# Scaling q of the two prologue units on GpSimd instead of VectorE

**Profile.** The page is one execution under the profiler, slowest core; times in us unless marked ns, Lnnn a source line. Parts: engine busy times, 40 slices in busy tenths (PEclk is TensorE's granted clock), DMA queues, the critical chain, the costliest instruction groups (busy, mean ns, idle before and its releaser), DMA issues.

```text
span 890.5 us, 14420 instructions
## 1 busy us (share of the span) xinstructions
PE 881.7 (99%) x5820; PEld 743.8 (84%) x5820; DVE 456.7 (51%) x619; ACT 289.1 (32%) x539; POOL 303.1 (34%) x267
## 2 busy tenths in 40 slices
PE   8999999999999999999999999999999999999998
PEld 7899988888888888888888888888888888888887
DVE  8988766656575756652255533333333333333332
ACT  4533232223223222222354432332332332323232
POOL 5433232322322323222243343252343253343322
PEclk9999999999999999999999999999999999999999
DMA  9621212031111202001023000100100100100101
GB/s 302 216 84 42 84 53 87 1 88 34 52 45 43 87 1 86 2 25 48 27 93 100 18 1 1 36 0 1 36 1 0 36 1 1 36 1 1 36 1 35
DMA packets 32018, 41.04 MB, mean 46 GB/s; under 512 B 2128, under 2 KB 22096, under 8 KB 31952
## 3 DMA queue, kind: packets, MB, share of 16 engines
q1 hardware_dynamic: 31440, 39.88, 14.7%
q10 hardware_dynamic: 512, 0.25, 0.1%
HBM read 35.40 MB, written 4.72 MB: 45 GB/s over the span
## 4 chain that ended last, share of the span: by engine, by line
PE 91%; issue 5%; POOL 3%; DVE 0%; ACT 0%; POOLq 0%; DVEq 0%
PE y_ps L847 14%; PE y_ps L848 14%; PE y_ps L849 14%; PE h_ps L847 10%; PE h_ps L849 10%; PE h_ps L848 10%; PE a_ps L786 3%; PE a_ps L848 3%; PE a_ps L849 3%; PE a_ps L847 3%; POOL g_lo L396 2%; PE t_ps L848 1%; PE t_ps L849 1%; PE t_ps L847 1%; PE t_ps L772 1%
## 5 line engine op out<-in xcount | busy, mean ns | idle before, releaser
L396 POOL TENSOR_TENSOR g_lo<-g,g_hi 128x512 fp32r<-128x512 f32 (+1 forms) x208 | 255.9, 1230 | 570.5 <-ACT g_hi L488 570.5
L847 PE MATMUL y_ps<-g_lo,w_hi 128*128 128x512 f32 (+1 forms) x622 | 232.5, 374 | 2.4 <-POOL g_lo L396 2.3
L848 PE MATMUL y_ps<-g_hi,w_hi 128*128 128x512 f32 (+1 forms) x622 | 231.7, 373 | 0.0
L849 PE MATMUL y_ps<-g_hi,w_lo 128*128 128x512 f32 (+1 forms) x622 | 231.7, 373 | 0.0
L481 ACT ACTIVATE g<-h_ps 128x512 f32<-128x512 f32 (+1 forms) x151 | 83.4, 552 | 364.0 <-PE h_ps L849 354.4
L660 DVE SCALAR_TENSOR_TENSOR g<-g 128x512 f32<-128x512 f32 x96 | 66.4, 692 | 227.6 <-ACT g L481 227.6
L847 PE MATMUL h_ps<-x_lo,w_hi 128*128 128x512 f32 (+1 forms) x453 | 169.5, 374 | 0.8 <-DVE g L653 0.5
L849 PE MATMUL h_ps<-x_hi,w_lo 128*128 128x512 f32 (+1 forms) x453 | 166.2, 367 | 0.0
L848 PE MATMUL h_ps<-x_hi,w_hi 128*128 128x512 f32 (+1 forms) x453 | 166.1, 367 | 0.0
L653 DVE SCALAR_TENSOR_TENSOR g<-g,slopes,h_ps 128x512 f32<-128x512 f32 (+1 forms) x112 | 74.9, 668 | 131.4 <-ACT g L481 130.5
L847 PEld LDWEIGHTS y_ps<-g_lo,w_hi 128*128 128x128 f32 x622 | 117.0, 188 | 24.5 <-issue 3.0
(11 more groups left out here) (102 smaller groups left out, 790.9 us busy)
## 6 DMA issues: line engine op xcount, KB each, us to landing
qk_sb<-qk SPq DMA_DIRECT2D x24, 448.0 KB, 5.1
v_sb<-v SPq DMA_DIRECT2D x24, 256.0 KB, 3.3
y_all<-w SPq DMA_DIRECT2D x16, 384.0 KB, 10.1
alpha_sb<-decays SPq DMA_DIRECT2D x23, 224.0 KB, 3.5
y<-y_all SPq DMA_DIRECT2D x17, 256.0 KB, 2.5
qk_sb<-w SPq DMA_DIRECT2D x8, 384.0 KB, 3.0
alpha_sb<-w SPq DMA_DIRECT2D x4, 384.0 KB, 3.2
att<-w SPq DMA_DIRECT2D x4, 384.0 KB, 2.9
```

Of the source, the lines that this page charges most:

```text
L396: nc.gpsimd.tensor_tensor(g_lo[:, s % G_RING, 0:w_], g32[:, s % G32_RING, 0:w_], g_hi[:, s % G_RING, 0:w_].bitcast(F32), ALU.subtract).the ...
L847: nc.tensor.matmul(out_, wh, lo, start=start, stop=False)
L848: nc.tensor.matmul(out_, wh, hi, start=False, stop=False)
L849: last = nc.tensor.matmul(out_, wl, hi, start=False, stop=stop)
```

**Starting point.**

| | before |
|---|---|
| time, median of 3 runs (lowest to highest) | 891.89 us (891.89 to 892.11) |
| the profiled execution: its time / its span | 892.18 us / 890.5 us |
| TensorE busy | 881.7 us (99%) |
| VectorE busy | 456.7 us (51%) |
| GpSimd busy | 303.1 us (34%) |
| VectorE busy from 4 to 12 us | 7.58 of 8 us |
| GpSimd busy from 4 to 12 us | 0.38 of 8 us |
| VectorE busy from 20 to 50 us | 29.53 of 30 us |
| TensorE busy from 20 to 40 us | 18.07 of 20 us |
| mean of a GpSimd subtraction, 208 of them, 512 or 256 columns | 1.23 us |

**Computes.**

```python
for t in range(S):
    state = alpha[:, :, t, :, None] * state + np.einsum('bhd,bhe->bhde', k[:, :, t], v[:, :, t])
    y[:, :, t] = np.einsum('bhd,bhde->bhe', q[:, :, t], state)
...
h = x @ w_in                                            # first layer
g = np.maximum(h, 0.0) + alpha * np.minimum(h, 0.0)
x = g @ w_out
...
h = x @ w_in                                            # second layer
g = np.where(h >= 1, h, np.where(h <= -1, 0.0, (h + 1) ** 2 / 4))
y = g @ w_out
```

**Patch.** GpSimd scales q of units 0 and 1, right after it has copied the last column of that unit's product. VectorE leaves q out for these two units and goes on from k to the next product. Nothing else differs; later units are as before.

```diff
-            keep_last(0)
-            keep_last(1)
+            def scale_q(u):
+                pool.wait_ge(qk_loaded[u], 16)
+                q = qk_of(u)[0:ROWS, 0]
+                nc.gpsimd.tensor_tensor(q, q, by_pair(prod[0:ROWS])[:, :, 1:SEG], ALU.mult).then_inc(q_scaled, 1)
+
+            for u in range(2):
+                keep_last(u)
+                scale_q(u)
 
             pool.wait_ge(q_scaled, 2)
             split_in(0)
...
                 k = qk_of(u)[0:ROWS, 1]
                 nc.vector.tensor_tensor(k, k, by_pair(inv[0:ROWS])[:, :, 1:SEG], ALU.mult).then_inc(k_scaled, 1)
+                if u < 2:
+                    return
                 q = qk_of(u)[0:ROWS, 0]
                 dve.wait_ge(first_half_done, 1)
                 nc.vector.tensor_tensor(q, q, by_pair(prod[0:ROWS])[:, :, 1:SEG], ALU.mult).then_inc(q_scaled, 1)
```

**Estimate beforehand.** The prediction took a VectorE chain in the first 13 us (product, inverse, k, q per unit, then TensorE's scores) as the bound. Two units at +0.6 us each gave +1.2 us: 893.1 us, between 891.3 and 894.3.

**Outcome.** New time over old: 1.0025, so close to no change.

The changed kernel takes 893.74 us (median of 7 runs, 893.48 to 894.96) against 891.94 us (7 runs, 891.89 to 892.11). By the medians it is slower by 1.80 us, a ratio of 1.0020; over all runs the ratio is 1.0025, 95% interval 1.0016 to 1.0034.

The account below looks back on a forecast made before the run.

Parts of the forecast that it names:

- the two engines would shut each other out: Prologue: GpSimd's new q contends with VectorE's inverse scan (1.23 us) and k, and they go one after another.
- The price of q on GpSimd: Prologue, units 0 and 1: one q taken as 1.3 us on GpSimd, where VectorE took 0.69 us.
- each unit would lose 0.6 us, in any order, and both would count: Prologue: second product waits for unit 0's q, scores for unit 1's; 2 x 0.6 = +1.2 us, or +0.14%.
- the three in a row: Each prologue unit: inverse scan, k and GpSimd's q one after another in any order, +0.6 us per unit.
- its rival: Prologue: q hides under scan and k, saving 0.69 us before the second product; 891.2 us; no separate chance given.
- the delay passes through the first block nearly whole: Behind the prologue: the first block keeps VectorE busy without gaps, so a prologue shift reaches the end nearly whole.

**Why the prediction was right in its range and wrong in its parts.**

The main cause of the 1.80 us: in the second prologue unit GpSimd's work holds up VectorE, twice, on the path to TensorE's scores. GpSimd's q keeps VectorE's inverse scan waiting for 1.01 us (2.24 instead of 1.23 us), and the weight split that GpSimd begins next keeps VectorE's scaling of k waiting for 0.61 us (1.30 instead of 0.69 us). Together they make the level of 893.5 us, 1.6 us above before, at which four of the seven runs lie. With the second unit's q put back on VectorE the kernel took 892.05 us, beside 891.96 us of the kernel before on that chip.

The forecast was 893.1 us, 1.2 us above before. The range of 891.3 to 894.3 us held the median of 893.74 us; three single runs lay above it. That the sum came as near as it did was luck, as the two units below show. The likeliest outcome, within 0.2%, had been given a chance of 0.76, and slower by over 0.2% one of 0.20; the medians stand at a ratio of 1.0020 and the interval, 1.0016 to 1.0034, reaches to both sides of that line, so the runs don't settle between these two.

**That the two engines would shut each other out** was right, and it was what decided. When GpSimd multiplied only 128 of 512 columns in the second unit (the others were left unscaled), its instruction got shorter by 0.78 us and VectorE's scan by 0.78 us; when the weight split was held back until k was scaled, k fell from 1.30 to 0.69 us. A scan held in this way stands in the trace of before as well: a later unit's inverse scan, issued at 23.06 us behind a weight split of GpSimd (22.08 to 23.81 us), took 1.84 us instead of 1.23 and ended 1.09 us after the split, the same 1.09 us as behind q. The Trainium skill's page "SBUF — State Buffer", section "Who interferes with whom", says so: a VectorE instruction with two SBUF inputs contends with a GpSimd instruction that reads SBUF, and the second to issue waits for the first to end. The traces agree: the changed kernel's scan, issued 0.03 us behind GpSimd's q, ends 1.09 us after it.

**The price of q on GpSimd**, estimated at 1.3 us, was measured at 1.18 us where it came first, against 0.69 us on VectorE. The Trainium skill's page "GPSIMD Engine Reference", section "4.1 Engine selection", puts two-input arithmetic on GpSimd at about twice VectorE's time; here it is 1.7 times.

**That each unit would lose 0.6 us, in any order, and both would count**, was the step that failed; the sum of 1.2 us came out near because one part was too large and the other too small.

- *First unit: 0.6 us forecast, nothing measured.* With only this unit's q moved, the second product started at 7.92 us, against 7.91 before, and the kernel took 892.05 us, within the noise of before. After the scan's end GpSimd's q needed another 0.97 us (1.18 us where nothing held it), and k followed in 0.55 us: 1.52 us, against 1.33 us before from the scan's end to the end of k and q on VectorE. The difference of 0.19 us is nearly made up at the hand-over: before, the product waited for the end of VectorE's own q and began 0.09 us after it; now q is done 0.47 us before the product starts, and the product is taken up 0.08 us before k ends.
- *Second unit: 0.6 us forecast, 1.55 to 1.62 us measured.* Here what follows the chain is not a product that waits for q, but TensorE's transposes, which wait for k alone and take 0.60 us. Before, VectorE's 0.69 us for q were nearly hidden behind them: scores began 0.61 us after the transposes' start, and 0.54 us after it in the changed kernel, where q was long done. So moving this q could save 0.07 us at most, and the rest of what holds up scan or k is lost. In the terms of the forecast: the three in a row, from the scan's issue to the last of them, took 3.57 us instead of 2.57, of which the weight split made 0.6 us and q itself 0.4 us; and the transposes, which VectorE's q had covered, now follow the last of the three instead of running beside it, which makes another 0.55 us. The prediction had seen that the transposes cover the saving, and named it for its rival only; it didn't apply it to its own sum, and it had no term for the weight split, which q's earlier end sets free to meet k.

**That the delay passes through the first block nearly whole** was right. The start of VectorE's first activation of the block, counted from its first scan so that the arrival of the first transfer drops out, tells each kernel's time:

| kernel | first scan to first activation, us | more than before | time more than before, us |
|---|---|---|---|
| before | 17.86 - 3.66 = 14.20 | | |
| only the first unit's q moved | 17.87 - 3.65 = 14.22 | 0.02 | 0.09 |
| first unit's q and a quarter of the second's moved, weight split held back | 18.26 - 3.50 = 14.76 | 0.56 | 0.58 |
| both moved, weight split held back | 19.17 - 3.62 = 15.55 | 1.35 | 1.40 |
| both moved, TensorE's gap filled | 19.39 - 3.51 = 15.88 | 1.68 | 1.69 |
| both moved, profiled run with the clock drop | 20.71 - 3.46 = 17.25 | 3.05 | 894.96 - 891.94 = 3.02 |

**TensorE's clock** had no term in the prediction. In the profiled run of the changed kernel the granted clock fell to 0.50, the lower level (1.2 GHz), after TensorE's gap of 1.66 us in front of the second unit's transposes; this and two more of the seven runs took 894.85 to 894.96 us, with a mean granted clock of 0.998. The drop cost another 1.35 us (the means of the two groups, 894.92 and 893.58 us). With five more dummy matmuls in that gap all 11 runs took 893.44 to 893.94 us. The length of the gap alone doesn't decide it: with only the first unit's q moved TensorE stood still for 1.63 us in front of the first unit's transposes, and its clock stayed at 1.00. What else does is not shown. The median of the changed kernel, 893.74 us, lies in the group without the drop, as the slowest of its four, so the drop explains the spread and at most some 0.2 us of the median.

**What to carry to other kernels.**

Moving a two-input operation from VectorE to GpSimd beside other two-input operations of VectorE, all in SBUF, did not run them side by side here: they ran one after the other, at GpSimd's longer time (1.18 against 0.69 us). I would expect such a move to pay only where VectorE is idle or reads one of its operands from PSUM; no run here tried that. Before such a move, ask for each instance which consumer ends last (here the product in one unit, the transposes of k in the other), and what GpSimd begins next once it is through earlier. When a clock drop behind a short gap of TensorE shows in some of the runs, filling the gap with dummy matmuls is worth a try; here the long runs were then gone, while the median stayed (893.65 against 893.74 us).

**What the runs showed of the hardware.**

- A gap of TensorE of 1.66 us in front of the second unit's transposes was followed by a granted clock of 0.50 to 0.67 for some 3 us in the profiled run; three of seven runs of that kernel had the longer time. With gaps of 0.56 and 1.06 us at that place none of 11 runs each was long. A gap of 1.63 us in front of the first unit's transposes, in the kernel with only that unit's q moved, was followed by no drop, and none of its 11 runs was long.
- The exclusion reached a small instruction with one input in SBUF as well: VectorE's scaling of 16 slopes took 0.17 us where it was issued ahead of a weight split of GpSimd, and 0.34, 0.62 and 0.63 us in three kernels in which it was issued during one, ending 0.02 to 0.03 us after the split each time. In the run with the held split this gave back about 0.4 us of the gain.
- VectorE instructions with one operand in PSUM stayed clear of it. In the timeline of the changed kernel VectorE's masks (scores from PSUM, mask from SBUF) and a weight split of GpSimd start together at 12.77 us, and neither waits: the split takes 1.00 us, against 1.12 us where it met the scan, and the two masks 1.28 us:

```profile
12.77 1.28 DVE L608 TENSOR_TENSOR att<-a_ps,causal 128x512 f32<-128x512 f32 x2
12.77 1.00 POOL L378 TENSOR_TENSOR w_lo<-y_all,w_hi 128x384 fp32r<-128x384 f32 x1 [0.47 <-ACT w_hi L445]
```
